# Moving the making of folded weight parts and of pairs' sums in the last stage of a three-block kernel

### What is the reference?

```python
# attention -> mixture of 4 experts -> gated block
x = softmax(mask(q @ k.T / sqrt(64)) + bias) @ v          # B=2, 8 heads, S=768, head 64
x = x.transpose(0, 2, 1, 3).reshape(1536, 512)
p = domain_probs / (domain_probs.sum(-1, keepdims=True) + 1e-9)
x = sum(p[:, e:e+1] * (relu(x @ w1[e]) @ w2[e]) for e in range(4))   # w1 512x1024, w2 1024x512
a, b = x @ v1, x @ v2                                      # 512x1024 each
out = ((a * b) @ w3) @ w_out                               # w3 1024x1024, w_out 1024x512
```

### What was edited?

In the last stage, ScalarE's high parts and GpSimd's low parts of the first two folded pieces (`DOWN_PARTS` 0 to 7) are made during groups 5 to 7; before, ScalarE made 0 to 3 at the end of group 6, 4 to 7 at the start of group 7, and GpSimd made all eight from pair 3 on. GpSimd's sums for the first two pieces move from ahead of pair 0 to between the low parts of pairs 0 and 1. The sum T1 of pair 0 moves from group 0 into group 1. The sum T2 of each pair is made ahead of `pair_h_low` and no longer waits for ScalarE's copy of h22, which now comes behind it. In group 7 ScalarE takes the snapshot of the first down product (`down_snap`) behind T2's high part.

```diff
     def gated_h22(self, act, p):
-        act.wait_ge(self.m_made[1], KF + 2 * p + 2)
+        act.wait_ge(self.t_made, self.pair_count(p, T2))
...
+    def down_highs(self, act, n0, first, last):
+        for m, p in DOWN_PARTS[first:last]:
+            self.down_high(act, n0 + m, p)
...
         for q in range(KF):
             p = q // 2
+            if q == KF - 2:
+                self.down_highs(act, n0, 2, 3)
             if 1 <= q < KF - 1:
                 self.snap(act, i0 + q + 1)
+            if q == KF - 2:
+                self.down_highs(act, n0, 3, 4)
             if q == KF - 1:
-                for m, k in DOWN_PARTS[4:8]:
-                    self.down_high(act, n0 + m, k)
+                self.down_highs(act, n0, 6, 8)
+            if q == 1:
+                self.pair_high(act, p, T1)
             self.gated_kept(act, q)
-            if q == KF - 1:
-                self.down_snap(act, DOWNS * E)
+            if q == KF - 3:
+                self.down_highs(act, n0, 0, 2)
             if q % 2 == 0:
                 if p:
                     self.pair_high(act, p - 1, T3)
-                self.pair_high(act, p, T1)
+                if q == KF - 2:
+                    self.down_highs(act, n0, 4, 6)
+                if q:
+                    self.pair_high(act, p, T1)
             else:
                 self.gated_h22(act, p)
-                for b in self.pair_sums(p)[1:3 if q < KF - 1 else 4]:
-                    self.pair_high(act, p, b)
-            for m, k in {KF - 2: DOWN_PARTS[0:4], KF - 1: DOWN_PARTS[8:]}.get(q, ()):
-                self.down_high(act, n0 + m, k)
-                if (m, k) == (2, 2):
-                    self.down_snap(act, DOWNS * E + 1)
+                self.pair_high(act, p, T2)
+                if q == KF - 1:
+                    self.down_snap(act, DOWNS * E)
+                    self.pair_high(act, p, T3)
+                self.pair_high(act, p, T4)
+        self.down_highs(act, n0, 8, 13)
+        self.down_snap(act, DOWNS * E + 1)
+        self.down_highs(act, n0, 13, 16)
...
-        for n in range(2):
-            self.down_sums(pool, n0 + n)
         for p in range(KH - 1):
             self.gated_h11_low(pool, p)
-            self.pair_lows(pool, p, self.pair_sums(p))
+            self.pair_lows(pool, p, (T1,))
+            if p == 2:
+                self.parts_low(pool, E, 0, 2)
+            self.pair_lows(pool, p, (T2, T4))
+            if p < 2:
+                self.down_sums(pool, n0 + p)
+            else:
+                self.parts_low(pool, E, 2, 5)
+            self.pair_lows(pool, p, (T3,))
         p = KH - 1
-        self.parts_low(pool, E, 0, 2)
         self.gated_h11_low(pool, p)
+        self.parts_low(pool, E, 5, 6)
         self.pair_lows(pool, p, (T1,))
-        self.parts_low(pool, E, 2, 8)
+        self.parts_low(pool, E, 6, 8)
         self.down_s1_s3(pool, n0 + 2)
         self.pair_lows(pool, p, (T2, T3, T4))
...
         if b == T2:
-            dve.wait_ge(self.h_high[22], self.pair_h(p))
+            dve.wait_ge(self.m_made[1], KF + 2 * p + 2)
...
+            if q == 1:
+                self.pair_sum(dve, p, T1)
         self.gated_sums(dve, 1, q, rest)
         self.gated_product(dve, 1, q)
         if q % 2 == 0:
-            self.pair_sum(dve, p, T1)
+            if q:
+                self.pair_sum(dve, p, T1)
             return
+        self.pair_sum(dve, p, T2)
         self.pair_h_low(dve, p, 21)
-        self.pair_sum(dve, p, T2)
```

### What did one profiled run look like?

One profiled execution on the slowest core, in us unless ns is written; L12 is line 12 of the kernel. 1 busy time (PEld: TensorE's weight loads), 2 busy tenths in 40 slices (PEclk: granted clock), 3 DMA queues, 4 the chain that ended last, 5 costly groups with the idle time before them and its releaser, 6 DMA issues. The chain is left out here.

```text
span 798.7 us, 14038 instructions
## 1 busy us (share of the span) xinstructions
PE 786.9 (99%) x4702; PEld 747.7 (94%) x4702; DVE 479.0 (60%) x1037; ACT 341.2 (43%) x731; POOL 543.9 (68%) x509
## 2 busy tenths in 40 slices
PE   9999999999999999999999999999999999999988
PEld 8777779999999999999999899999999999989987
DVE  6896787513624623635767258368577577787731
ACT  5577785423422431523444337136146146323431
POOL 3489898694592683776696438839829839953393
PEclk9999999999999999999999999999999999999999
DMA  7943466864573564544399541571662662658212
GB/s 264 404 143 124 180 229 227 331 260 165 198 260 143 198 237 161 202 191 165 123 372 376 209 134 59 184 258 54 198 244 62 202 232 80 208 181 284 93 53 84
DMA packets 53627, 155.18 MB, mean 194 GB/s; under 512 B 6176, under 2 KB 12336, under 8 KB 53552
## 3 DMA queue, kind: packets, MB, share of 16 engines
q1 hardware_dynamic: 50176, 147.24, 51.5%
q10 hardware_dynamic: 3312, 6.95, 2.5%
q0 software_dynamic: 64, 0.03, 0.1%
HBM read 103.31 MB, written 50.88 MB: 193 GB/s over the span
## 5 line engine op out<-in xcount | busy, mean ns | idle before, releaser
L50 PE MATMUL bank<-bh,ah 128*128 128x384 f32 x672 | 225.5, 336 | 2.7 <-DVE bl L1383 0.9
L52 PE MATMUL bank<-bh,al 128*128 128x384 f32 x672 | 224.6, 334 | 0.0
L51 PE MATMUL bank<-bl,ah 128*128 128x384 f32 x672 | 224.5, 334 | 0.0
L50 PEld LDWEIGHTS bank<-bh,ah 128*128 128x128 f32 x672 | 126.1, 188 | 4.8 <-issue 3.0
L51 PEld LDWEIGHTS bank<-bl,ah 128*128 128x128 f32 x672 | 126.2, 188 | 0.1
L52 PEld LDWEIGHTS bank<-bh,al 128*128 128x128 f32 x672 | 126.2, 188 | 0.0
L50 PE MATMUL bank<-sh,ah 128*128 128x384 f32 x280 | 94.5, 338 | 4.0 <-POOL al L1297 2.9
L51 PE MATMUL bank<-sl,ah 128*128 128x384 f32 x280 | 94.2, 337 | 0.0
L52 PE MATMUL bank<-sh,al 128*128 128x384 f32 x280 | 94.2, 336 | 0.0
L50 PE MATMUL bank<-hh,w2h 128*128 128x384 f32 x256 | 85.5, 334 | 0.0
L51 PE MATMUL bank<-hl,w2h 128*128 128x384 f32 x256 | 85.5, 334 | 0.0
(11 more groups left out here) (176 smaller groups left out, 1630.3 us busy)
## 6 DMA issues: line engine op xcount, KB each, us to landing
raw<-weights SPq DMA_DIRECT2D x56, 512.0 KB, 3.6
splits<-ah SPq DMA_DIRECT2D x24, 896.0 KB, 4.1
splits<-al SPq DMA_DIRECT2D x24, 896.0 KB, 6.5
ah<-splits SPq DMA_DIRECT2D x48, 256.0 KB, 3.6
al<-splits SPq DMA_DIRECT2D x48, 256.0 KB, 4.3
ah<-splits SPq DMA_DIRECT2D x24, 384.0 KB, 4.8
al<-splits SPq DMA_DIRECT2D x24, 384.0 KB, 5.9
k<-k SPq DMA_DIRECT2D x8, 704.0 KB, 7.0
```

The source lines that it names most:

```text
L50: nc.tensor.matmul(out, wh, xh, start=start, stop=False, skip_group_check=adds_on)
L51: nc.tensor.matmul(out, wh, xl, start=False, stop=False, skip_group_check=adds_on)
L52: return nc.tensor.matmul(out, wl, xh, start=False, stop=stop, skip_group_check=adds_on)
```

### How long did it take before?

| | |
|---|---|
| median of 3 runs | 803.32 us |
| profiled execution, its time | 800.54 us |
| its span | 798.7 us |
| PE busy | 786.9 us, 99% |
| POOL busy | 543.9 us, 68% |
| DVE busy | 479.0 us, 60% |
| ACT busy | 341.2 us, 43% |

### What did the forecast say?

TensorE, 99% busy, was taken to bound the kernel where the change acts. From 803.3 us, less 4.9 (2.9 wait + 2.0 slow matmuls), plus 0.5 for new waits, it gave 798.9 us, between 797.5 and 801.2.

### Did it help?

Faster: a run takes 0.94% less time than it did.

The changed kernel took 794.49 us (median of 6 runs, 793.98 to 795.20). The kernel before, run beside it, has a median of 801.55 us over 6 runs (800.44 to 804.75; its first three gave the 803.32 us above). That is 7.1 us less by the medians. The ratio is 0.9906, 95% interval 0.9887 to 0.9926: 7.5 us less, between 5.9 and 9.1. The profiled executions took 800.54 us before and 794.00 us after, with spans of 798.7 and 792.1 us.

The account below looks back on a forecast made before the run.

Parts of the forecast that it names:

- one wait of 2.9 us: Last stage, TensorE waiting until 765.1 us for the low part of folded-weight part (1,0); claimed to go, 2.9 us less.
- the slow matmuls behind it: TensorE from 765.1 to 769.2 us, 12 matmuls at 0.32 us, read as a lowered clock; claimed to go, 2.0 us less.
- the next late sum: T2 of pair 3, wanted by TensorE near 766.8 us; claimed ready near 764, its low part near 766.1.
- took off 0.5 us: Allowance of 0.5 us off the gain for short new waits around T2 of pair 3 and the other two pieces' parts.
- the fifth weight part: Part (1,0), reached by GpSimd in the group at 763.79 us; claimed ready near 757, five microseconds before TensorE wants it.
- The way to the other side: GpSimd late with T2 of pair 3 or later pieces; TensorE stalls 3 us or more, clock falls: 804.5 us; slower, chance 0.07.
- the forecast of -4.4 us: Whole kernel: 4.9 us less for the wait and slow matmuls, 0.5 us more for new waits, 803.3 to 798.9 us.
- held by ScalarE's queue: T2 of pair 3, summed at 767.90 us before; claimed ready near 764 once summed behind the last gated product.

### Why was the prediction right in kind and wrong in size?

**The main cause.** The change took the kernel from 801.55 to 794.49 us. TensorE, which bounds it, lost 10.0 us to waits and a slow clock in the last stage before and 3.0 us after, by one profile of each. The folded weights' parts made early are the larger share: that move alone took the kernel from 801.54 to 796.35 us (ratio 0.9938). GpSimd's weight sums moved out of VectorE's way are the rest: alone they gave 800.29 us, ratio 0.9977, 1.8 us less by the ratio. The two together, with nothing else of the change, gave 794.56 us, as fast as the changed kernel.

**The step that failed.** The forecast took one wait of 2.9 us and the slow matmuls behind it as all that the change takes away. It put six other waits of TensorE that went or shrank, by 4.2 us together, at nothing. It also timed TensorE's arrival at the next late sum as if those waits stayed, so it took off 0.5 us there where the new wait cost 1.87 us. The two errors work against each other, and that the forecast was not further off is luck.

**Right: faster, and by which mechanism.** The forecast was that the 2.9 us wait for the fifth weight part goes, and with it the slow matmuls behind it. Both went: the parts' low halves started 12.6 us earlier (744.86 against 757.45 us), and the granted clock was 1.00 from 766 to 780 us, where it had been 0.89.

**Right: the slow matmuls were the stall's doing.** The stall was followed by matmuls 0.32 us apart in place of 0.17. The changed kernel has a new wait of 1.6 us, for the low part of the sum T2 of pair 3. With two more subtractions of GpSimd ahead of that part the wait was 3.8 us and the kernel slowed by 4.6 us. In its profile 18 matmuls at 0.32 us lost 2.6 us; the granted clock was 0.56 over 768 to 774 us, as it was at its lower level of 1.2 GHz to 773.3 us and at 2.4 GHz behind. Behind the waits of 1.6 us and below the granted clock was 1.00, 2.4 GHz. The Trainium skill, "TensorE: Matmul & The Clock Gate", "Back-to-back issue gap", gives the start-to-start time of a matmul by itself at the lower level as its columns divided by 1.2 GHz. For 384 columns that is an estimate of 0.32 us, and the trace agrees.

**Wrong: the list of waits that the change acts on.** The forecast took "the one large wait of the last stage", 2.9 us, and left the smaller ones out. The view of TensorE's waits, read to its end, had more.

- A wait of 1.1 us at 758.8 us, put down to "issue" and so passed over. It was the wait for the first weight part: GpSimd's low part of it began at 757.45 and took 1.27 us, to 758.72, and TensorE went on at 758.82. Made early, it saved 1.36 us.
- Four waits from 702 to 715 us, 2.83 us in all, nearly all of it (2.64 us) gone after the change. Three of them went with GpSimd's weight sums, whose move the forecast did not price. While GpSimd added and subtracted from 700.7 to 708.8 us, VectorE's subtractions with both operands in SBUF took 1.08 us; with GpSimd idle they took 0.56 us. With the sums moved alone the kernel gained 1.8 us by the ratio. With all of the change but that move VectorE was slow again and the kernel took 795.83 us. Moving T1 of pair 0 alone, the rival cause, took away the fourth wait but gave a ratio of 1.0001.
- A wait of 1.09 us at 720 us, also put down to "issue", of which 0.19 us went.

The Trainium skill, "SBUF — State Buffer", "SBUF: two separate sides", says that GpSimd and VectorE share a pair of ports, and that when VectorE has two operands in SBUF and GpSimd reads SBUF, whichever starts first holds the pair for its whole instruction while the other waits. The trace agrees: VectorE's subtractions started 1.0 us apart, in step with GpSimd's instructions of 0.93 to 1.05 us, and its sum with an operand from a bank took 0.55 us in the same stretch (707.12 us).

**Wrong: the price of the new wait.** The forecast had T2 of pair 3 ready 0.7 us ahead of TensorE and took off 0.5 us for short waits; it cost 1.87 us. TensorE came to it at 762.6 us, not 766.8, as 4.2 us of earlier waits had gone too (2.64 + 0.19 + 1.36). The low part came at 764.3 us, 1.8 us ahead of the forecast's 766.1, which made up for less than half of that. GpSimd's queue held it: its high part was ready at 761.0 us, and GpSimd, at work without a gap since 754.08 us, made two weight parts and two weight sums first. The way to the other side that the forecast named, T2 of pair 3 late, thus came in part: not by 3 us or more, and the clock did not fall.

**Sizes.** The stall was forecast as 2.9 us and cost 3.18 from start to start. The clock was forecast as 2.0 us and cost 1.58: the forecast counted 12 matmuls from 765.1 to 769.2 us where the timeline has 14, and the first three of them still started 0.17 to 0.28 us apart. So the forecast of -4.4 us becomes -4.4 - 2.64 - 0.19 - 1.36 - 0.28 + 0.42 + 1.37 = -7.08 us. These sizes are of one profile each; executions of the kernel before spread from 800.44 to 804.75 us, so its loss is not the same in all of them. The rest of the miss of 4.4 us (798.9 against 794.49) is the starting point: 803.32 us was the median of three runs, and six gave 801.55 us, 1.8 us lower.

**Not needed.** Summing each T2 without a wait for ScalarE and moving T1 of pair 0 and the snapshot gave nothing that can be measured: without them the kernel took 794.56 us. The reordering cut the waits of TensorE near 714 and 720 us (from 1.7 to 1.1 us in all, from start to start), and with it the one for T2 of pair 3 was 1.6 us in place of 0.4. The forecast had this T2 "held by ScalarE's queue" before and freed by the new order. That queue was itself behind an instruction that waited 4.01 us for the stalled TensorE: with the weight parts made early and the old order kept, T2 was summed at 763.45 us in place of 767.90.

### What carries over to other kernels?

When TensorE bounds a kernel, add up all of its waits in the stage before pricing a change, the small ones and those put down to "issue" too: here they held 5.3 of the 8.5 us that waits cost in the stage before (2.83 + 1.09 + 1.36). Give a GpSimd instruction that reads and writes SBUF a place where VectorE idles or has an operand in a bank: here VectorE's instructions of that kind took 0.55 to 0.57 us beside GpSimd's sums, before and after their move, where its subtractions within SBUF had taken 1.08 us. That cost is paid by VectorE, and by whoever waits for VectorE. After removing early waits, time the later ones again from the new arrival, as TensorE comes sooner and its suppliers may not.

### What did the runs show of the hardware that was not expected?

- Beside GpSimd's sums, VectorE's subtraction of 128x384 took 1.08 us in place of 0.56, and in one place 1.71 us; with one operand in a bank it took 0.55 us in the same stretch.
- A stall of 1.6 us left the granted clock at 1.00. One of 3.8 us was followed by 5.7 us of matmuls at 0.32 us. One of 2.9 us, with one of 1.1 us and 3.2 us of matmuls ahead of it, was followed by three matmuls at full speed and then by 3.5 us of slow ones. The two kernels that kept this pair of waits (the weight sums moved alone, T1 of pair 0 moved alone) show much the same.
- A wait that the view calls 0.64 us cost 0.88 us from start to start, and others likewise 0.2 to 0.3 us more than their entry. The view counts from the modelled end of the last matmul (0.34 us behind its start, where the next one could start after 0.17), and the second matmul behind a wait starts 0.25 to 0.28 us after the first in place of 0.17.
